# Routing in a fused attention and mixture-of-experts kernel: another order for the first three rounds

### What does this kernel compute?

```python
def _moe_ref(x, w_gate, w1, w2):
    N, D = x.shape                       # 1536, 512
    E = w_gate.shape[1]                  # 8
    cap = N // E                         # 192
    logits = x @ w_gate
    order = np.argsort(-logits.flatten())
    assigned = -np.ones(N, dtype=np.int64)
    counts = np.zeros(E, dtype=np.int64)
    for idx in order:
        tok, e = (int(idx) // E, int(idx) % E)
        if assigned[tok] >= 0 or counts[e] >= cap:
            continue
        assigned[tok] = e
        counts[e] += 1
    out = np.zeros((N, D), dtype=np.float32)
    for e in range(E):
        mask = assigned == e
        out[mask] = np.maximum(x[mask] @ w1[e], 0.0) @ w2[e]   # w1[e] 512x1024, w2[e] 1024x512
    return out

def reference(q, k, v, n_sink, window, ...):
    x = attention(q, k, v)               # 2 x 8 heads x 768 x 64, a window of 128 and 4 sinks
    x = _moe_ref(x, w_gate, w1, w2)
    h = x @ w_in                         # 512 x 2048
    g = np.maximum(h, 0.0) + alpha * np.minimum(h, 0.0)
    return g @ w_out                     # 2048 x 512
```

### Which lines change?

In round 0, the wish is made without the penalty for full experts and without the free mask (`first_wanted`). `fillers` is two instructions instead of four, in all rounds. `assign(0)` hands `got` itself to TensorE. `fill_expert` is split in two: `fill_slots`, which leads to the picks, and `fill_rest`, which holds among others the number of the expert that the weight load waits for. In rounds 0 and 1 `fill_rest` comes behind the picks, and in round 0 the keys of round 1 are made before the token numbers are written. TensorE turns the first tokens ahead of the first counts of round 1; it has 7 instead of 14, 8 instead of 10, and none instead of 4 `keep_clock` matmuls in three places. The counts of round 2 are spread from behind product 6 to behind product 11.5 of the second expert, instead of 4 to 11.5.

```diff
--- before.py
+++ after.py
@@ -590,6 +590,7 @@
                 nc.gpsimd.memset(free[:, :], 1.0).then_inc(consts_ready, 1)
                 nc.gpsimd.memset(cap_val[:, :], BIG).then_inc(consts_ready, 1)
                 nc.gpsimd.memset(assigned[:, :, :], 0.0).then_inc(consts_ready, 1)
+                nc.gpsimd.memset(want[:, :, E], 1.0).then_inc(consts_ready, 1)
                 nc.gpsimd.iota(token_no[:, :].rearrange("p (i b) -> p i b", b=B), [[P, QB], [S, B]], base=0, channel_multiplier=1,
                                allow_small_or_imprecise_dtypes=True).then_inc(consts_ready, 1)
 
@@ -1077,6 +1078,16 @@
             def per_expert(t):
                 return t[:, :].unsqueeze(1).to_broadcast([P, NT, E])
 
+            def first_wanted():
+
+                chain.after(nc.vector.tensor_reduce(out=best[:, :], in_=logit[:, :, :], axis=AX, op=ALU.max))
+                nc.vector.tensor_tensor(out=key[:, :], in0=best[:, :], in1=cap_val[:, :], op=ALU.min).then_inc(key_ready, 1)
+                chain.after(nc.vector.tensor_tensor(out=eq[:, :, :], in0=logit[:, :, :], in1=per_tile(best), op=ALU.is_equal))
+                chain.after(nc.vector.tensor_tensor(out=eq[:, :, :], in0=eq[:, :, :], in1=expert_no[:, :, :], op=ALU.mult))
+                chain.after(nc.vector.tensor_reduce(out=pick[:, :], in_=eq[:, :, :], axis=AX, op=ALU.max))
+                nc.vector.tensor_tensor(out=want[:, :, 0:E], in0=eq[:, :, :], in1=per_tile(pick), op=ALU.is_equal)\
+                  .then_inc(want_ready, 1)
+
             def wanted_key(r):
 
                 chain.after(nc.vector.tensor_tensor(out=lm[:, :, :], in0=logit[:, :, :], in1=per_expert(full_pen), op=ALU.add))
@@ -1131,23 +1142,28 @@
                 dve.wait_ge(want_ready, r + 1)
 
 
-                chain.after(nc.vector.tensor_tensor(out=lack[:, :, :], in0=COUNT, in1=want[:, :, 0:E], op=ALU.mult))
-                chain.after(nc.vector.tensor_reduce(out=off[:, :], in_=lack[:, :, :], axis=AX, op=ALU.add))
-                chain.after(nc.vector.scalar_tensor_tensor(out=fills[:, :], in0=off[:, :], scalar=1.0, in1=BEHIND,
+                chain.after(nc.vector.scalar_tensor_tensor(out=lack[:, :, :], in0=COUNT, scalar=1.0, in1=want[:, :, 0:E],
                                                            op0=ALU.is_equal, op1=ALU.mult))
-                nc.vector.tensor_reduce(out=part_max[:, :], in_=fills[:, :], axis=AX, op=ALU.min).then_inc(part_ready, 1)
+                nc.vector.tensor_tensor_reduce(out=eq[:, :, :], in0=BEHIND.unsqueeze(2).to_broadcast([P, NT, E]), in1=lack[:, :, :],
+                                               scale=-1.0, scalar=0.0, op0=ALU.mult, op1=ALU.max,
+                                               accum_out=part_max[:, :]).then_inc(part_ready, 1)
 
             def first_filler(r):
                 dve.wait_ge(across_done, r + 1)
-                chain.after(nc.vector.tensor_reduce(out=top[:, :], in_=ACROSS, axis=AX, op=ALU.min))
+                chain.after(nc.vector.tensor_reduce(out=top[:, :], in_=ACROSS, axis=AX, op=ALU.max, negate=True))
 
             def assign(r):
 
-                chain.after(nc.vector.scalar_tensor_tensor(
+                taken = nc.vector.scalar_tensor_tensor(
                     out=got[:, :, :], in0=BEHIND.unsqueeze(2).to_broadcast([P, NT, E + 1]), scalar=top[:, 0:1], in1=want[:, :, :],
-                    op0=ALU.is_le, op1=ALU.mult))
-                nc.vector.tensor_tensor(out=assigned[:, :, :], in0=assigned[:, :, :], in1=got[:, :, 0:E], op=ALU.add)\
-                  .then_inc(round_done, 1)
+                    op0=ALU.is_le, op1=ALU.mult)
+                if r == 0:
+                    taken.then_inc(round_done, 1)
+                    dve.wait_ge(round_done, 1)
+                else:
+                    chain.after(taken)
+                    nc.vector.tensor_tensor(out=assigned[:, :, :], in0=assigned[:, :, :], in1=got[:, :, 0:E], op=ALU.add)\
+                      .then_inc(round_done, 1)
                 chain.after(nc.vector.tensor_tensor(out=free[:, :], in0=free[:, :], in1=got[:, :, E], op=ALU.subtract))
                 chain.after(nc.vector.tensor_scalar(out=cap_val[:, :], in0=free[:, :], scalar1=2 * BIG, scalar2=-BIG,
                                                     op0=ALU.mult, op1=ALU.add))
@@ -1163,28 +1179,38 @@
 
             def fill_expert(r):
 
+                fill_slots(r)
+                fill_rest(r)
+
+            def fill_slots(r):
+
 
 
                 e = r % 2
                 dve.wait_ge(loads_counted, r + 1)
                 chain.after(nc.vector.scalar_tensor_tensor(out=full_new[:, e, :], in0=LOADS, scalar=float(CAP),
                                                            in1=full[:, :], op0=ALU.is_ge, op1=ALU.subtract))
-                nc.vector.tensor_tensor(out=numbered[:, :], in0=full_new[:, e, :], in1=expert_no[:, 0, :], op=ALU.mult)
-                nc.vector.tensor_tensor(out=full[:, :], in0=full[:, :], in1=full_new[:, e, :], op=ALU.add)
-                chain.after(nc.vector.tensor_tensor(out=lack[:, :, :], in0=assigned[:, :, :],
+                chain.after(nc.vector.tensor_tensor(out=lack[:, :, :], in0=assigned[:, :, :] if r else got[:, :, 0:E],
                                                     in1=full_new[:, e, :].unsqueeze(1).to_broadcast([P, NT, E]), op=ALU.mult))
-                nc.vector.tensor_reduce(out=off[:, 0:1], in_=numbered[:, :], axis=AX, op=ALU.add)
-                nc.vector.tensor_scalar(out=full_pen[:, :], in0=LOADS, scalar1=float(CAP), scalar2=-BIG,
-                                        op0=ALU.is_ge, op1=ALU.mult)
+                nc.vector.tensor_scalar(out=start_row[0:1, :, 0:E], in0=LOADS[0:1, :].unsqueeze(1).to_broadcast([1, NT, E]),
+                                        scalar1=1.0 - CAP, scalar2=None, op0=ALU.add).then_inc(room_ready, 1)
                 chain.after(nc.vector.scalar_tensor_tensor(out=lack[:, :, :], in0=SLOTS, scalar=1.0, in1=lack[:, :, :],
                                                            op0=ALU.add, op1=ALU.mult))
+                chain.after(nc.vector.tensor_reduce(out=slot[:, :], in_=lack[:, :, :], axis=AX, op=ALU.add))
+
+            def fill_rest(r):
+
+                e = r % 2
+                nc.vector.tensor_tensor(out=numbered[:, :], in0=full_new[:, e, :], in1=expert_no[:, 0, :], op=ALU.mult)
+                chain.after(nc.vector.tensor_tensor(out=full[:, :], in0=full[:, :], in1=full_new[:, e, :], op=ALU.add))
+                nc.vector.tensor_reduce(out=off[:, 0:1], in_=numbered[:, :], axis=AX, op=ALU.add)
+                chain.after(nc.vector.tensor_scalar(out=full_pen[:, :], in0=full[:, :], scalar1=-BIG, scalar2=None, op0=ALU.mult))
+                if r == 0:
+                    nc.vector.tensor_tensor(out=assigned[:, :, :], in0=assigned[:, :, :], in1=got[:, :, 0:E], op=ALU.add)
                 if r >= 2:
                     dve.wait_ge(w2_loaded[e], 16 * (r // 2))
                 nc.vector.tensor_scalar(out=expert_of[e][:, :], in0=off[:, 0:1], scalar1=-1.0, scalar2=float(E),
                                         op0=ALU.mult, op1=ALU.add).then_inc(expert_known, 1)
-                nc.vector.tensor_scalar(out=start_row[0:1, :, 0:E], in0=LOADS[0:1, :].unsqueeze(1).to_broadcast([1, NT, E]),
-                                        scalar1=1.0 - CAP, scalar2=None, op0=ALU.add).then_inc(room_ready, 1)
-                chain.after(nc.vector.tensor_reduce(out=slot[:, :], in_=lack[:, :, :], axis=AX, op=ALU.add))
 
             def picks(r, tiles):
 
@@ -1222,18 +1248,18 @@
 
             dve.wait_ge(consts_ready, CONSTS)
             dve.wait_ge(x_ready, STEPS)
-            wanted_key(0)
-            wanted(0)
+            first_wanted()
             for n in range(9, len(PIECES)):
                 compare_piece(n)
             fillers(0)
             first_filler(0)
             assign(0)
-            fill_expert(0)
+            fill_slots(0)
             for tiles in PARTS:
                 picks(0, tiles)
+            fill_rest(0)
+            wanted_key(1)
             token_numbers(0)
-            wanted_key(1)
             wanted(1)
             compare_all(1)
 
@@ -1244,10 +1270,11 @@
                     fillers(1)
                     first_filler(1)
                     assign(1)
-                    fill_expert(1)
+                    fill_slots(1)
                     picks(1, PARTS[0])
                     y_rest(0, 0)
                     picks(1, PARTS[1])
+                    fill_rest(1)
                     token_numbers(1)
                     wanted_key(2)
                     y_rest(0, 1)
@@ -1281,13 +1308,15 @@
                     for m in range(DC):
                         y_rest(r + 1, m)
                     return
-                for c in range(3, 9):
+                turn = 8 if j == 0 else 9
+                for c in range(3, turn):
                     compare(r + 2, c)
                 y_rest(r + 1, 0)
-                for c in range(9, 11):
```

(33 more changed lines are left out.)

### What did one profiled run look like?

One profiled execution on the slowest core, in us unless ns is written; L12 is line 12 of the kernel. 1 busy time (PEld: TensorE's weight loads), 2 busy tenths in 40 slices (PEclk: granted clock), 3 DMA queues, 4 the chain that ended last, 5 costly groups with the idle time before them and its releaser, 6 DMA issues.

```text
span 618.4 us, 12737 instructions
## 1 busy us (share of the span) xinstructions
PE 603.4 (98%) x4866; PEld 549.9 (89%) x4866; DVE 403.8 (65%) x1144; ACT 308.4 (50%) x727; POOL 195.8 (32%) x194
## 2 busy tenths in 40 slices
PE   8899999999899999999999999999999999999996
PEld 4789997589899899899998998999989899999995
DVE  5889999796487788645777885457767510045552
ACT  6998885221225665412256554122665642346663
POOL 5899851101023333110133331101343310123231
PEclk9999999799999999999999999999999999999999
DMA  7887755462700360055012500550117610000001
GB/s 229 296 307 273 273 172 192 169 231 79 271 2 10 116 225 1 19 180 205 2 30 109 213 1 30 170 203 2 46 44 277 230 52 0 1 1 1 2 1 51
DMA packets 31380, 72.89 MB, mean 118 GB/s; under 512 B 2900, under 2 KB 2968, under 8 KB 31320
## 3 DMA queue, kind: packets, MB, share of 16 engines
q1 hardware_dynamic: 27392, 61.22, 28.6%
q0 software_dynamic: 1984, 6.29, 3.1%
q10 hardware_dynamic: 1944, 4.56, 2.1%
HBM read 65.74 MB, written 6.33 MB: 117 GB/s over the span
## 4 chain that ended last, share of the span: by engine, by line
PE 90%; ACT 3%; DVE 2%; POOL 2%; issue 1%; DMA 1%; POOLq 0%; DVEq 0%; ACTq 0%
PE bank L1768 22%; PE bank L1783 22%; PE bank L1678 14%; PE bank L1669 13%; PE bank L1557 3%; PE bank L1457 3%; PE bank L1399 3%; PE bank L1419 3%; PE bank L1481 1%; DMA rank_row<-key_row 1%; PE bank L1370 1%; PE bank L1626 1%; PE bank L1647 1%; ACT prob L755 1%; DVE beats L1101 1%
## 5 line engine op out<-in xcount | busy, mean ns | idle before, releaser
L672 POOL TENSOR_TENSOR wi_lo<-w_in,wi_hi 128x512 fp32r<-128x512 f32 x64 | 91.0, 1424 | 269.8 <-ACT wi_hi L860 269.8
L1101 DVE TENSOR_SCALAR beats<-rank_row,key 128x512 bf16<-128x512 f32 (+11 forms) x144 | 90.6, 655 | 11.5 <-PE bank L1559 11.5
L1783 PE MATMUL bank<-wo_lo,g_hi 128*128 128x512 f32 x192 | 75.9, 395 | 0.0
L1783 PE MATMUL bank<-wo_hi,g_hi 128*128 128x512 f32 x192 | 75.8, 395 | 0.0
L1783 PE MATMUL bank<-wo_hi,g_lo 128*128 128x512 f32 x192 | 75.6, 394 | 0.0
L1352 DVE SCALAR_TENSOR_TENSOR g<-bank,g_neg 128x384 f32<-128x384 f32 x64 | 35.4, 554 | 50.6 <-ACT g_neg L912 50.6
L910 ACT ACTIVATE g_neg<-bank 128x384 f32<-128x384 f32 x64 | 31.4, 491 | 66.3 <-PE bank L1768 65.4
L1342 DVE TENSOR_TENSOR g_lo<-g,g_hi 128x384 fp32r<-128x384 f32 x64 | 45.4, 709 | 19.3 <-ACT g_hi L917 19.1
L886 ACT ACTIVATE h_t<-bank 128x192 f32<-128x192 f32 x64 | 21.1, 330 | 73.8 <-PE bank L1669 73.8
L1768 PE MATMUL bank<-y_hi,wi_hi 128*128 128x384 f32 x256 | 56.8, 343 | 0.0
L1768 PE MATMUL bank<-y_lo,wi_hi 128*128 128x384 f32 x256 | 55.2, 337 | 0.0
(11 more groups left out here) (193 smaller groups left out, 1326.4 us busy)
## 6 DMA issues: line engine op xcount, KB each, us to landing
w_a<-moe_w SPq DMA_DIRECT2D x8, 1024.0 KB, 5.1
w_a<-moe_w SPq DMA_DIRECT2D x4, 2048.0 KB, 11.0
w_b<-moe_w SPq DMA_DIRECT2D x8, 1024.0 KB, 5.0
w_b<-moe_w SPq DMA_DIRECT2D x4, 2048.0 KB, 11.6
k_raw<-k_t SPq DMA_DIRECT2D x11, 512.0 KB, 4.6
q_raw<-q_t SPq DMA_DIRECT2D x11, 512.0 KB, 4.0
w_in<-moe_w_in SPq DMA_DIRECT2D x8, 512.0 KB, 4.7
w_out<-moe_w_out SPq DMA_DIRECT2D x8, 512.0 KB, 5.1
```

The costliest lines, as they stand in the source:

```text
L672: nc.gpsimd.tensor_tensor(out=wi_lo[:, f % 2, :, :], in0=w_in[:, :, f * P:(f + 1) * P], in1=wi_hi[:, f % 2, :, :].bitcast(F32), op=ALU.sub ...
L1101: return nc.vector.tensor_scalar(out=beats[:, c % 3, lo:hi], in0=rank_row[:, lo:hi], scalar1=key[:, c:c + 1], scalar2=None, op0=op)
L1783: last = nc.tensor.matmul(DOWN_BANK[t][:, :], a[:, f % 3, t * P:(t + 1) * P], w[:, f % 2, :], start=(f == 0 and n == 0), stop=(f == FC - 1 ...
```

### How long did it take before?

| | before |
|---|---|
| time, median of 3 | 620.1 us |
| the profiled execution's own time | 620.2 us |
| its span | 618.4 us |
| PE busy | 603.4 us (98%) |
| DVE busy | 403.8 us (65%) |
| ACT busy | 308.4 us (50%) |
| POOL busy | 195.8 us (32%) |
| chain that ended last | PE 90%, ACT 3%, DVE 2%, POOL 2% |
| mean granted TensorE clock | 0.994 of full speed |

### What did the forecast say?

From 130 us on TensorE works almost without a gap, so its start on the first expert and a few later waits set the time. Gains of 1.5 + 0.5 + 0.9 = 2.9 us gave 617.3 us, range 615.9 to 619.6.

### What happened to the run time?

| | before | changed |
|---|---|---|
| time, median of 5 | 620.2 us (619.97 to 622.15) | 627.83 us (627.65 to 629.53) |
| span of the profiled execution | 618.4 us | 626.1 us |
| PE busy | 603.4 us | 604.4 us |
| chain that ended last | PE 90%, ACT 3%, DVE 2%, DMA 1% | PE 85%, DVE 5%, ACT 4%, DMA 3% |

The account below looks back on a forecast made before the run.

Parts of the forecast that it names:

- I take off 0.4 us: Before the first expert: the weight load, 2.3 us later, shares the queues with the gather; 0.4 us deducted for that.
- 1.5 us earlier was forecast: Start of the first expert: shorter vector work and fewer fillers ahead of it let it begin about 1.5 us earlier.
- the unlikely way out: With fewer fillers TensorE's clock rises some microseconds later and both experts' late weights are waited for: about 621.5 us.
- The 0.9 us for placing the third round's counts later: Second expert: the 0.90 us wait for the third round's beats vanishes when its counts come two products later.
- forecast sum of 2.9 us: Whole kernel: 1.5 us before the first expert, 0.5 between the experts and 0.9 from the third round's beats.
- forecast 0.5: Between the experts: four fillers, 1.03 us, go; the gather limits that gain to about 0.5 us.

### Why was the prediction wrong?

It forecast 617.3 us, 2.9 us less, and gave slower a chance of 0.05. The kernel took 627.8 us, 1.2% more. The main cause is that the number of the expert is made behind the picks (the instructions that mark the full expert's tokens). The weight load waits for that number, and so 1 MB of weights goes out within half a microsecond of the gather, the small transfer that fetches the rows for the first product. The gathers land 5.3 to 7.0 us after their issue instead of 2.8 to 3.9. With that order alone put back the ratio to the kernel before falls from 1.0116 to 1.0035. The kernel before with the number late in the first two rounds has a ratio of 1.0057, and its first product starts 2.3 us later; its remaining loss is mostly another effect of that edit, 2.0 us of waiting in the later rounds, as told below.

**The step that failed: "I take off 0.4 us" for the shared queues.** The prediction saw that the load comes 2.3 us later and shares the queues with the gather, and priced that at 0.4 us. Measured, it is 3.1 us on the median gather (6.4 against 3.3 us). The first product starts 1.4 us later than before, where 1.5 us earlier was forecast. The delay goes with how far ahead the load goes out: issued 3.3 us ahead of the first gather, that gather took 3.9 us; 1.7 us ahead, 5.4 us; within half a microsecond, 6.9 to 8.0 us. The Trainium skill, "DMA: Bandwidth & Descriptors", section "Queues, rings and completion order", says that each DMA engine takes turns between the queues it has work for, a packet at a time. No run here shows the turns. The traces show only that the small transfer is not done ahead of the big one: in the changed kernel both end at about the same time, at 128.2 and 129.4 us for the gathers and 129.1 us for the load.

**The step that was taken for the unlikely way out: the clock.** The prediction's other side was a late clock and late weights, at 621.5 us. The late thing that mattered was the gather. Once its rows are waited for, for 2.68 us with TensorE's fillers at an end, the granted clock is 0.50 from 130 to 135 us and the next two products take 2.9 and 2.3 us instead of 1.55 each. Between the experts the four products take 7.15 us instead of 5.47. So a late gather was paid twice: 1.4 us of late start and 2.0 us of slow products at the first expert, and 1.7 us more of slow products at the second. With 12 and 5 more fillers laid over the two waits, the gathers as late as ever, all products are fast and the ratio falls to 1.0029. With the old numbers of fillers put back it is 1.0098, since they end at 126.3 us and the rows come later; only the second expert's products are fast again there. The fillers taken away are therefore not the main cause; an uncovered wait is. The Trainium skill, "TensorE: Matmul & The Clock Gate", section "What's actually happening", names the same two levels, 1.2 GHz after idle time and 2.4 GHz after busy time, and the traces agree as to the stretch behind the wait (0.50 granted from 130 to 135 us after 1.83 us of work in five). They have another such stretch, ahead of the first expert, that is not explained here; it is told at the end of this section.

**What was left out: the split of the fill in the later rounds.** The prediction has no term for the rounds beside the final network. The fill is the run of short VectorE instructions that marks an expert as full and numbers its tokens. With the small instructions no longer set between its dependent steps, the keys beside the network are begun about 0.3 us later against GpSimd, 0.03 us behind the start of one of its long instructions (a split of a weight tile), and 12 elements take 1.27 us. TensorE has only those keys to go on with and waits 1.0 us, twice. With the old order in rounds 2 to 7 alone both waits vanish; the ratio is 1.0093, too near 1.0116 for the time alone to show it. The kernel before, once three of these instructions are moved in the same way, has the same two waits: its key begins 0.01 us behind the split and takes 1.28 us. The Trainium skill, "SBUF — State Buffer", section "Who interferes with whom", says that a VectorE instruction with two SBUF inputs and a GpSimd instruction that reads SBUF exclude each other, and the later one waits for the whole of the other; the key's end just behind the split's end agrees.

**The 0.9 us for placing the third round's counts later** were right as a wait that goes (none for beats is left in the changed kernel) and wrong as a gain. With the gathers on time TensorE waits 1.2 to 1.4 us at that place for the second half of the second expert's weights, whose issue hangs on the gather and which lands 8.3 to 8.5 us after it instead of 6.2.

**What was right: the gain itself.** With both orders undone and all else of the change kept, the kernel has a ratio of 0.9943, 3.5 us less, and its first product starts 2.2 us earlier. The shorter steps, the sum off the path, the second keys first, tokens turned first and fewer `keep_clock` matmuls gain together; no run tells their shares apart. That this comes near the forecast sum of 2.9 us is in part luck. In the profiled execution, 2.7 us shorter than before, 2.2 us are gained ahead of the first product (forecast 1.5), 0.9 us up to the second expert (forecast 0.5), and 0.4 us are lost in the second expert (forecast 0.9 gained). By the ratios the two reorderings took 10.7 us from that.

What stays open: the place of the stretch at half clock ahead of the first expert differs between traces with the same instructions there (0.66 granted from 120 to 125 us in one, 1.00 in another), whose first products start 2.5 us apart. In the kernel before the clock is granted at 0.59 from 115 to 120 us, while TensorE is busy for 4.97 of the 5 us, and in the changed kernel it is granted in full from 110 to 125 us. No run here tells what places it. It may be why the single effects, 5.0 and 1.4 us, do not add up to the joint 10.7 us; this is not shown.

### What carries over to other kernels?

Before an instruction is moved off the critical path, follow its semaphore to what it releases: three instructions of 0.2 us each that looked like bookkeeping started a 1 MB load, and here it was better issued three microseconds ahead of the small gather than beside it. Fillers that keep the clock have to reach to the end of the wait and not to a fixed count, since idle time ahead of long matmuls can be paid again in their clock: ahead of the first expert waits of 2.15 us and more were, and one of 1.31 us was not. Where VectorE and GpSimd run side by side, small dependent instructions should be looked at against GpSimd's long ones, in every round that a helper serves and not only in the one that was to be changed; a shift of 0.3 us turned 0.17 us into 1.27 us.

### What did the hardware show that was not expected?

- A gather of up to 128 rows issued beside a 1 MB load landed after 5.3 to 7.0 us, and after 2.8 to 3.9 us when the load went out three microseconds ahead. Over all kernels with the number late it was 4.8 to 8.0 us. With the load 1.7 us ahead it was 4.2 and 5.4 us, with 2.6 us ahead 3.2 to 3.4 us.
- A VectorE `tensor_tensor` on 12 elements a partition took 1.27 us when it began 0.03 us behind a GpSimd `tensor_tensor`, and 0.17 us when it began 0.23 us ahead of one.
- `tensor_tensor_reduce` of 96 elements with an accumulated result took 0.26 us and 0.08 us for reading the accumulator, against 0.25, 0.17 and 0.17 us for the three instructions that it replaced.
